# Band sums of chunk 4 moved behind slot 0, and 48 instead of 64 columns of weights in two kinds of small matmul

## What was changed

VectorE's three instructions of `sum_bands(4)` leave their place ahead of slot 0 and stand at the end of slot 0's share of attention and weights. In `read` and `new_states` the weights are the head's 48 columns, and 48 rows of PSUM are written in place of 64.

```diff
@@ VectorE
             split_weight(7)
             gate(0)
             split_weight(8)
-            sum_bands(4)
 
             for n in range(SLOTS):
                 rest_of_gated(n)
...
                     after(*step_at(n))
                 if W_HEAD + n < NW:
                     split_weight(W_HEAD + n)
+                if n == 0:
+                    sum_bands(4)
                 for g in split_at(n):
                     split_x(g)
@@ TensorE, read
                         last = nc.tensor.matmul(
-                            y_bank(a)[y_row(a, h):y_row(a, h) + HB, y_cols(a)],
-                            v_sb[:, first:first + HB], A_own[:, h, c, a, :],
+                            y_bank(a)[y_row(a, h):y_row(a, h) + D, y_cols(a)],
+                            v_sb[:, first:first + D], A_own[:, h, c, a, :],
                             start=(a < 2), stop=not takes_state(g), skip_group_check=True)
@@ TensorE, new_states
                                 last = nc.tensor.matmul(
-                                    new_state(p, c)[h * HB:(h + 1) * HB, a * D:(a + 1) * D],
-                                    k_turned[:, c, at_col:at_col + HB], v_sb[:, first:first + D],
+                                    new_state(p, c)[h * HB:h * HB + D, a * D:(a + 1) * D],
+                                    k_turned[:, c, at_col:at_col + D], v_sb[:, first:first + D],
                                     start=(a == 0), stop=True, skip_group_check=True)
```

## The program it belongs to

```python
# r, k, v, w: (4, 8, 768, 48); u: (8, 48)
for t in range(S):
    cur = np.einsum('bhd,bhe->bhde', u[None] * kt, vt)
    y[:, :, t] = np.einsum('bhd,bhde->bhe', rt, state + cur)
    state = wt[:, :, :, None] * state + np.einsum('bhd,bhe->bhde', kt, vt)
x = y as (3072 tokens, 384)
h = x @ w_in                                   # 384 -> 2048
x = (h * np.clip(h + 3, 0, 6) / 6) @ w_out     # 2048 -> 384
out = ((x @ w1) * (x @ w2)) @ w3 @ w_out2      # 384 -> 1024 -> 1024 -> 384
```

## The kernel as it stood

| | us |
|---|---|
| median of 3 runs | 921.59 (918.28 to 923.42) |
| the profiled execution | 919.46 |
| its span, first to last instruction | 917.7 |

### One profiled run, no edit

One profiled execution on the slowest core, in us unless ns is written; L12 is line 12 of the kernel. 1 busy time (PEld: TensorE's weight loads), 2 busy tenths in 40 slices (PEclk: granted clock), 3 DMA queues, 4 the chain that ended last, 5 costly groups with the idle time before them and its releaser, 6 DMA issues.

```text
span 917.7 us, 22942 instructions
## 1 busy us (share of the span) xinstructions
PE 893.5 (97%) x9988; PEld 805.8 (88%) x9988; DVE 556.3 (61%) x746; ACT 316.7 (35%) x532; POOL 266.0 (29%) x209
## 2 busy tenths in 40 slices
PE   8997989999999999999999999999999999999998
PEld 4555989999999999999999999998888888888887
DVE  5999987878787887878788853552222232222221
ACT  0324443343433344343434343542132222222212
POOL 0565646363636363636363600000000000000000
PEclk9999999999999999999999999999999999999999
DMA  9996524444344434343435101521020202000000
GB/s 301 338 288 227 146 68 135 108 136 127 123 118 131 120 115 123 114 123 115 122 115 137 36 20 39 191 82 52 1 69 1 69 1 70 0 35 1 8 28 34
DMA packets 62483, 93.29 MB, mean 102 GB/s; under 512 B 7928, under 2 KB 48463, under 8 KB 62383
## 3 DMA queue, kind: packets, MB, share of 16 engines
q1 hardware_dynamic: 59390, 88.16, 31.7%
q10 hardware_dynamic: 2992, 3.67, 1.4%
HBM read 76.07 MB, written 11.01 MB: 95 GB/s over the span
## 4 chain that ended last, share of the span: by engine, by line
PE 82%; DVE 9%; DMA 3%; issue 3%; POOL 1%; SPq 1%; ACT 1%; ACTq 0%; DVEq 0%
PE ps_acc L1101 11%; PE ps_acc L1103 10%; PE ps_acc L1102 10%; PE ps_h L1103 10%; PE ps_h L1102 10%; PE ps_h L1101 10%; PE ps_lv L1138 4%; PE ps_lv L1102 4%; PE ps_lv L1103 4%; PE ps_lv L1101 4%; DMA tok_a<-in_k 3%; DVE k_sb L810 2%; DVE A_own L922 2%; PE ps_acc L1176 1%; POOL tok_a L544 1%
## 5 line engine op out<-in xcount | busy, mean ns | idle before, releaser
L544 POOL TENSOR_TENSOR tok_a<-tok_a 128x384 f32<-128x384 f32 x126 | 164.1, 1330 | 185.8 <-DMA tok_a<-in_k 185.8
L587 ACT ACTIVATE g_hi<-gated 128x512 fp32r<-128x512 f32 x144 | 91.0, 632 | 241.7 <-PE ps_acc L1103 126.7
L1101 PE MATMUL ps_acc<-g_hi,w_out_hi 128*128 128x256 f32 x576 | 171.7, 298 | 0.0
L1102 PE MATMUL ps_acc<-g_hi,w_out_lo 128*128 128x256 f32 x576 | 163.3, 284 | 0.0
L1103 PE MATMUL ps_acc<-g_lo,w_out_hi 128*128 128x256 f32 x576 | 163.2, 283 | 0.0
L1101 PE MATMUL ps_h<-x_hi,w_in_hi 128*128 128x256 f32 x576 | 162.2, 282 | 0.9 <-DVE gated L1000 0.9
L1102 PE MATMUL ps_h<-x_hi,w_in_lo 128*128 128x256 f32 x576 | 161.9, 281 | 0.0
L1103 PE MATMUL ps_h<-x_lo,w_in_hi 128*128 128x256 f32 x576 | 161.8, 281 | 0.0
L1083 DVE TENSOR_TENSOR gated<-gated,ps_lv 128x512 f32<-128x512 f32 x48 | 33.1, 689 | 186.3 <-PE ps_lv L1103 186.3
L1101 PEld LDWEIGHTS ps_acc<-g_hi,w_out_hi 128*128 128x128 f32 x576 | 109.9, 191 | 5.2 <-issue 1.7
L1103 PEld LDWEIGHTS ps_acc<-g_lo,w_out_hi 128*128 128x128 f32 x576 | 110.2, 191 | 0.0
(11 more groups left out here) (99 smaller groups left out, 1620.0 us busy)
## 6 DMA issues: line engine op xcount, KB each, us to landing
tok_a<-in_r SPq DMA_DIRECT2D x21, 768.0 KB, 4.0
tok_a<-in_w SPq DMA_DIRECT2D x21, 384.0 KB, 4.8
v_sb<-in_v SPq DMA_DIRECT2D x12, 384.0 KB, 4.2
x_scratch<-x_out SPq DMA_DIRECT2D x12, 384.0 KB, 4.3
x_in<-x_scratch SPq DMA_DIRECT2D x6, 768.0 KB, 6.0
tok_a<-in_k SPq DMA_DIRECT2D x22, 192.0 KB, 5.0
out<-x_out SPq DMA_DIRECT2D x5, 768.0 KB, 4.0
x_sb<-y_sb SPq DMA_DIRECT2D x138, 24.0 KB, 2.2
```

Of the source, the lines that this page charges most:

```text
L544: return nc.gpsimd.tensor_tensor(dst, x, y, ALU.mult)
L587: return nc.scalar.activation(dst, src, ACT.Copy, **scale)
L1101: nc.tensor.matmul(psum, hi, moving_hi, start=start, stop=False)
L1102: nc.tensor.matmul(psum, lo, moving_hi, start=False, stop=False)
```

## Measured

New time over old: 0.9958, so close to no change.

| | before | after |
|---|---|---|
| median of 20 runs, us | 919.93 (915.96 to 926.32) | 916.18 (913.94 to 919.90) |
| the profiled execution / its span | 919.46 / 917.7 | 917.41 / 915.6 |

The ratio is 0.9958, with a 95% interval from 0.9942 to 0.9974: 3.9 us faster, between 2.4 and 5.3. In a second set of nine runs beside the same kernel before, the changed kernel stood at 0.9945 (0.9926 to 0.9965), 5.1 us.

The account below looks back on a forecast made before the run. TensorE's matmuls cover 97% of the span, but VectorE's queue sets when level 2 of group 2 starts. Gains 2.3 + 1.8 + 0.2 + 0.2 = 4.5 us, from 921.59 to 917.1; own range 915.7 to 918.4, widened to 913.8 to 920.6.

Parts of the forecast that it names:

- three signs that it named for being wrong: Level 2 starting at 125 or later, VectorE waiting for GpSimd before chunk 5's band sum, or state products keeping their spacing.
- The first hole: TensorE's idle time before group 1's transposes: to shrink from 5.4 to 2.0 us, the clock probably holding.
- TensorE's lead: TensorE, 5 to 6 us early by slot 3, gives this back in waits before levels 1 and 2 of group 2.
- The gain of the move: Up to level 2 of group 2: VectorE waits of 3.56 us removed, less 1.3 for slowed products; 2.3, between 1.0 and 3.56.
- margin of 0.7 us at chunk 5: VectorE was to reach chunk 5's band sum at about 105.2, only 0.7 us after GpSimd's products end at 104.5.
- The 1.3 us for slowed products: Up to three more VectorE products run slowed beside GpSimd, 2.6 us at most; half taken as the net cost.
- taken back by chunk 5: Rival: GpSimd ends chunk 5 late, VectorE stops at its band sum, only the columns' 2.2 us remain; 919.4, chance 0.15.
- State products: With 48 weight columns, 32 instructions take 0.84 us, not 1.07; 1.8 us gained over groups 2 to 11.
- fewer columns bring nothing: Rival: a place of 64 weight columns costs what it costs, leaving only the move's 2.3 us; 919.3, chance 0.10.
- The 0.2 us of group 0: Group 0's 32 shorter state products free VectorE's state update in the head, gaining 0.2 us.
- Reads: Reads of y stay at 0.22 us per four, spaced by moving data; only first loads gain, taken as 0.2 us.
- The slower case: Chunk 5's tokens land late and VectorE stalls at its band sum; some 923 up to 928.9 us, chance 0.04.

Follow-up runs that it names:

- move alone: Kernel before with only the band sums of chunk 4 moved, weights keeping 64 columns; ratio 0.9992 (0.9969 to 1.0015).
- state products alone: Kernel before with 48 weight columns in the state products only, reads and band sums unchanged; ratio 0.9976 (0.9949 to 1.0003).
- chunk 5 cut short: Changed kernel without two of GpSimd's seven products of chunk 5, so its result is incomplete; ratio 0.9884 (0.9862 to 0.9907).
- the version that had it: Changed kernel with chunk 4's band sums right behind the scaling and split_weight(12) ahead of chunk 5's band sums; median 913.13 us, ratio 0.9917.

## Looking back

### Why the prediction held, point by point

917.1 was forecast, 916.18 measured; a gain of 4.5 us, and 3.9 came, 5.1 in the second set. That 917.1 itself is so near is in part luck: its base of 921.59, a median of three, lies 1.7 above the 919.93 of twenty. The total was right; the parts were not all. The lower end of its range, 915.7, is by its own terms 915.8. Of the three signs that it named for being wrong, one came: VectorE waits for GpSimd ahead of the band sum of chunk 5.

- **The first hole.** Forecast: transposes near 86.4 after 2 us, clock held. Measured: 86.71, 1.65 us, 1.00. Right, though split_weight(8) began 0.66 us earlier and two products were slowed ahead of the transposes (g_lo at 82.26 and r_sb at 85.18), not one.
- **TensorE's lead is given back.** A new wait ahead of level 1 was forecast at about 3 us and is 4.38. Ahead of level 2 it was to be 3.3 to 4; it is 1.19, because the clock fell in between and ate the lead: without the waits, level 1 to level 2 takes 8.03 us for 5.48. That fall was not foreseen. It did not delay level 2, which started at 124.32 where 122.7 was forecast because VectorE's merge came late. The fall behind level 2 is not tied to the move: it is there in the three traces in which TensorE had waited 2.27 us or more ahead of it (before, move alone, state products alone), and in none that had waited 1.45 or less.
- **The gain of the move, 3.56 - 1.3 = 2.3.** This is the step that failed. "VectorE with no wait at the band sum of chunk 4" was wrong (0.90), and so was the margin of 0.7 us at chunk 5: waits of 1.98, 2.96 and 4.28 in three traces. In the traces of the changed kernel both rest on an end of GpSimd's chunk 4 at 84.8, read from one mild execution: it ended at 89.5 and 88.6 there, with the load of chunk 5 behind it. With the move alone there was no wait at chunk 4; there the step from issue to GpSimd's start failed, taken as 4.67 us and measured as 7.35 (92.60 to 99.95). The 1.3 us for slowed products was wrong in its make-up: three scalings of slot 1 became fast (-2.4), others slow; busy time rose by 0.6. In the pair of traces the move gives 0; alone it gives 0.7, with 2 us either way; as what is left of the whole beyond the columns, 2 to 4.
- Whether the mean of the move is near 2.3 is not settled by these figures. If it is, the likely reason was not in the sum (argued, not shown): where GpSimd is late, the old place costs 4.7 us of waiting (two of the four traces of kernels with the old place and whole work), and there the move saves most. The rival "taken back by chunk 5" is half true: the wait is there in both traces of the changed kernel and with the move alone, and takes part of the gain.
- **State products.** 0.84 us forecast, 0.85 and 0.81 measured; 1.8 us to the end forecast, 1.5 seen on the mean of the traces. Right within what can be told, and for the blocks themselves the rival "fewer columns bring nothing" is out. The 0.2 us of group 0 was not looked at by itself.
- **Reads.** 0.22 us unchanged, as forecast; the 0.2 us for first loads were not seen. The rule of the Trainium skill in "TensorE: Matmul & The Clock Gate", section "The mechanism", that weight loads overlap matmuls only in another row group, would make these reads cheaper by the column. By the rows at 64, 48 and 32 columns, all 0.22 us, that does not happen here: their 128 moving columns space them.
- The slower case (tokens of chunk 5 late) did not decide. Its ingredient does occur: with the move alone, with chunk 5 cut short and with 32 columns they landed 7.3 to 7.8 us after the issue.

### What to carry over

A wait in one trace is one draw: before pricing a move by it, ask what sets the releaser's end, here GpSimd products that take 3.8 or 7.8 us. Single traces of one kernel differ by 2 us through one race, so the runs have the last word on a gain of that size. A consumer that also frees the buffer for the next load must not be put off lightly, since the delay can come back one load later. Where it is put off, independent work ahead of the next wait is worth a try: the version that had it was the fastest, for a reason still open. And cutting weight columns paid here for the matmuls with 48 moving columns, down to 48 columns of weights, and not for those with 128.

### What was not expected of the hardware

- GpSimd and VectorE slow each other by turns. VectorE's product of k_sb by the decays takes 0.69 us alone, 1.50 beside GpSimd; two of GpSimd's products took 3.84, 6.82 or 7.84 us beside the same VectorE instructions. The band reductions, with one input, took 1.74 to 1.75 everywhere. "SBUF — State Buffer", section "Who interferes with whom", in the Trainium skill has it so: a VectorE instruction with two SBUF inputs contends with a GpSimd instruction that reads SBUF, and whichever comes first blocks the other. The traces agree: behind level 0's merge the three VectorE instructions take 0.95, 0.55 and 0.68 us where VectorE is first and 1.56, 1.37 and 1.50 where GpSimd is. Which of them is first changes from run to run, and much of the spread between executions may come from it (argued, not shown).
- Two GpSimd products of 128 x 384 left out of chunk 5 moved the whole kernel by 4 to 7 us, more than their own 2.7 (the estimate made before the run); left out of chunk 4 in the kernel before, by 2.0.
- State products stop gaining at 48 columns: 1.02, 0.81, 0.78 us for 64, 48 and 32.
